# Another order of stages, evictions, solver steps and loads for the recurrence

## The chip, the cores and the metric

One core of one Trainium2 chip runs the whole program. The metric is device time in microseconds (us), the median of several executions; a profiled execution has its own time and is named as such.

## The reference, cut to what matters

Inputs r, k, v, w, a, b have shape (4 batches, 8 heads, 768 tokens, 40). For every batch and head a 40 x 40 state goes through 768 tokens:

```
y[t]  = r[t] . state
Sa    = state . a[t]
state = state * w[t] - outer(Sa, b[t]) + outer(v[t], k[t])
```

The result, as 3072 x 320, goes through a gated layer (x @ w_in to 2048 columns, a clipped square, @ w_out) and a second layer (the maximum of three products to 768 columns, @ w_out). All is float32; the dense products are made of high and low parts.

## The kernel before, in words

The recurrence is computed in chunks of 64 tokens. A group g (0 to 23) holds two chunks of each of two batches, and groups alternate between the two pairs of batches, so that the state which group g leaves is needed by group g+2 only. For each group there are nineteen small PE operations, each of 4 to 64 matmuls into one of five places in PSUM (`pair0` to `pair2`, `single0`, `single1`, chosen by the table `BANK`):

- the early ones, which need inputs alone: `w`, `a`, `b` (transposes), `dn` (transposes of the decay that DVE's `scan` made from w), `n` (the matrix of a triangular system);
- the late ones: `k`, `r`, `ak`, `g`, `gs`, `p`, `qt`, `z`, `vz`, `rr`, `st`, `ys`, `yt`, `xy`. `p` and `qt` complete the inverse of the triangular system, `gs` brings in the state, `z` solves, `xy` makes the outputs and the new state.

ACT and DVE evict each result (copy, or multiply by a mask), by the same name: ACT copies `w`, `b`, `r`, `k`, `p` (tile `low`), `gs` (tile `G`), `qt` (tile `invT`), `z`, `vz`, `st`, and squares two tiles for a bounds check (`rates`, `inverse`, L758). DVE does `scan` (L817), `dn` (a reciprocal, L825), `a`, `n`, `ak`, `bn`, `bk`, `rr`, `x`, `y`. POOL makes `kn` (L415) and `stT` (L405), and eliminates the 32 x 32 systems of up to four groups at once (a unit) in 30 steps of two operations (L450, L454) and a memset (L441); the first steps of unit 1 are made by DVE (L933, L937). SP carries systems to POOL's layout through DRAM (L303, L317, L322), the inverses back (L333, L348), loads v and r (L265) and stores y (L362). ACT's queue issues the loads of w, a, b and k (L268).

The order is written out by hand. `ORDER` gives, for each engine, one list of pairs (name, ahead): in stage s the engine works through the list and does each name for group s + ahead. `START` is a list for the stretch before stage 0, where the second number is a delay: in round i (0 to 19) the name is done for group i minus the delay, as long as that is below the lead (ahead in `ORDER`). `FINISH` takes the place of `ORDER` from stage 21 on. `sequence` turns the tables into the program of an engine. Waits for semaphores stand in each stage's function; an order changes which wait is met first, and never what is computed. An operation on PE also waits until the result that lay in its PSUM place before it has been evicted (`begin`).

`VECTOR_STEPS` says how many steps of unit 1 DVE takes, from round `VECTOR_FROM` of `START`. `FIRST_STEP` and `SOLVE_FROM`, `SOLVE_AT` say before which point POOL may not begin a unit. After stage 23 the dense layers run, with their own program; the first weights and inputs for them are prepared during stages 15 to 20 (`dense` in each list).

The functions that the change touches, and what calls them:

Of the kernel before, what the change touches and what calls it, by code (L numbers as in the profile page):

```python
# [8 lines left out]
ACT = mybir.ActivationFunctionType  # L9
# [35 lines left out]
def attention(nc, signals, w, a, b, k, r, v, xT, sysd, xtd, unsafe, early, y_stored, x, x1, w_in, win):  # L45
    with ExitStack() as ctx:
# [9 lines left out]
        def ring(name, n, shape, dt=F32):  # L56
# [50 lines left out]
            "PE": [("g", 0), ("p", 0), ("gs", 0), ("qt", 0), ("dn", 9), ("z", 0), ("ys", 0), ("w", 10), ("yt", 0),  # L107
                   ("vz", 0), ("k", 1), ("a", 9), ("r", 2), ("rr", 0), ("b", 9), ("ak", 1), ("st", -1), ("n", 9),
                   ("xy", 0)],
            "ACT": [("load w1", 10), ("load b0", 10), ("load b1", 9), ("load k0", 2), ("rates", 0), ("load k1", 2),  # L110
# [4 lines left out]
            "POOL": [("step", 0), ("step", 0), ("step", 0), ("step", 0), ("step", 0), ("stTc", -1), ("step", 0),  # L115
                     ("step", 0), ("total", -1), ("step", 0), ("step", 0), ("kn", 2)],
            "SP": [("load v0", 1), ("load r1", 2), ("solved", 1), ("system", 8), ("load r0", 2), ("unit", 8),
                   ("y", -1), ("inverse", 1), ("load v1", 2), ("dense", -1)],
        }
        FINISH = {  # L120
# [8 lines left out]
            "POOL": [("kn", 1), ("step", 0), ("step", 0), ("step", 0), ("step", 0), ("step", 0), ("step", 0),  # L129
                     ("step", 0), ("step", 0), ("step", 0), ("step", 0), ("stTc", 0), ("step", 0), ("total", -1)],  # L130
            "SP": [("solved", 2), ("system", -1), ("load v0", 2), ("dense", 11), ("load r0", 13), ("load r1", 10),
                   ("load v1", 3), ("inverse", 7), ("y", 3), ("unit", -1)],
        }
        START = {
# [1460 lines left out]
```

## Time and profile before

| | us |
|---|---|
| median of 3 runs | 1041.18 |
| lowest, highest | 1038.12, 1043.97 |
| the profiled execution, its own device time | 1043.04 |
| its span, first to last instruction | 1041.3 |
| before stage 0's `xy` is read | 97.2 |
| stages 1 to 14, each with early and late work | 204.8 |
| stages 15 to 20, late work alone | 81.5 |
| stages 21 to 23, the list `FINISH` | 37.5 |
| the dense layers | 620.3 |

The last five rows cut the span at the starts of DVE's operation `x` (L908), which reads the result of `xy` as soon as it is there: stage s is the time between two of them. PE is the busiest engine, and its busy time includes matmuls that the throttle slowed.

### The profile page before, as it was taken

How to read it: one execution, taken by the hardware profiler on the slowest of the kernel's cores; microseconds unless marked ns; L12 is line 12 of the kernel's file. 1: busy time of each engine (PE TensorE's matmuls, PEld its weight loads, DVE VectorE, ACT ScalarE, POOL GpSimd, SP SyncE). 2: the span in 40 equal slices, each digit the busy share in tenths (PEclk: the TensorE clock that was granted, in tenths of full speed). 3: DMA queues.
4: the chain of work that ended last, by engine and by line, in shares of the span. 5: the costliest groups of instructions: out<-in, count | busy, mean ns of one | idle time of the engine just before them, and what ended most of it. 6: DMA issues, size and time to landing. Idle time of an engine off the chain costs nothing.

```text
span 1041.3 us, 29777 instructions
## 1 busy us (share of the span) xinstructions
PE 957.6 (92%) x12330; PEld 803.1 (77%) x12330; DVE 509.7 (49%) x701; ACT 393.3 (38%) x719; POOL 456.2 (44%) x633
## 2 busy tenths in 40 slices
PE   5638998999998887998999999999999999999998
PEld 4527787788777676776888888888888888888887
DVE  8886665767552443796343324332433243324321
ACT  2214455555554455464233323322333143313321
POOL 4676876959688741242133213311331133123311
PEclk9967999999998899999999999999999999999999
DMA  5864656676645632462000100010001000100000
GB/s 94 140 114 84 122 98 132 109 139 106 130 80 116 115 64 40 138 182 69 1 26 1 31 1 26 0 30 0 25 0 30 0 25 0 30 0 26 1 0 26
DMA packets 242915, 61.27 MB, mean 59 GB/s; under 512 B 223728, under 2 KB 238832, under 8 KB 242800
## 3 DMA queue, kind: packets, MB, share of 16 engines
q1 hardware_dynamic: 147760, 44.86, 19.6%
q10 hardware_dynamic: 95040, 14.76, 8.8%
q8 instruction: 86, 1.41, 0.6%
q14 instruction: 29, 0.24, 0.1%
HBM read 44.89 MB, written 14.68 MB: 57 GB/s over the span
## 4 chain that ended last, share of the span: by engine, by line
PE 69%; DVE 8%; issue 7%; POOL 5%; ACT 4%; ACTq 4%; DMA 2%; SPq 2%; DVEq 0%; POOLq 0%
PE ring L1224 21%; PE acc L1224 17%; PE ring L1234 8%; PE acc L1290 4%; ACTq L268 3%; PE ring L1266 3%; PE single L487 3%; POOL sysX L454 2%; PE pair L522 2%; POOL prod L450 2%; PE pair L684 1%; PE pair L566 1%; PE pair L628 1%; PE single L587 1%; DVE rates L825 1%
## 5 line engine op out<-in xcount | busy, mean ns | idle before, releaser
L1412 POOL TENSOR_TENSOR hid_lo<-sq,hid_hi 128x512 fp32r<-128x512 f32 x132 | 173.4, 1314 | 444.6 <-ACT hid_hi L1351 444.6
L450 POOL TENSOR_TENSOR prod<-sysX 128x30 f32<-128x30 f32 (+14 forms) x193 | 102.2, 530 | 53.5 <-DMA sysX<-systems 34.5
L1463 DVE TENSOR_SCALAR clip<-ring 128x512 f32<-128x512 f32 x96 | 66.2, 689 | 116.6 <-PE ring L1234 113.9
L1351 ACT CAST hid_hi<-sq 128x512 fp32r<-128x512 f32 x132 | 82.1, 622 | 94.6 <-DVE sq L1469 72.6
L454 POOL TENSOR_TENSOR sysX<-sysX,prod 128x30 f32<-128x30 f32 (+14 forms) x193 | 106.4, 551 | 15.1
L1375 ACT ACTIVATE sq<-clip 128x512 f32<-128x512 f32 x96 | 60.7, 632 | 131.6 <-DVE clip L1463 129.6
L1469 DVE SCALAR_TENSOR_TENSOR sq<-clip,sq 128x512 f32<-128x512 f32 x96 | 70.3, 732 | 60.4 <-ACT sq L1375 60.4
L1494 DVE TENSOR_TENSOR sq<-ring,clip 128x512 f32<-128x512 f32 x36 | 24.9, 692 | 120.3 <-PE ring L1234 98.0
L1224 PE MATMUL acc<-hid_hi,wout_hi 128*128 128x512 f32 x192 | 75.8, 395 | 4.8 <-POOL hid_lo L1412 4.7
L1397 ACT COPY clip<-ring 128x512 f32<-128x512 f32 x36 | 21.2, 589 | 153.6 <-PE ring L1234 153.6
L1224 PE MATMUL ring<-x_hi,win_hi 128*128 128x512 f32 x192 | 75.0, 390 | 0.8 <-DVE settled L1566 0.8
L1224 PE MATMUL ring<-x_lo,win_hi 128*128 128x512 f32 x192 | 74.9, 390 | 0.0
L1224 PE MATMUL acc<-hid_lo,wout_hi 128*128 128x512 f32 x192 | 74.8, 390 | 0.0
L1224 PE MATMUL acc<-hid_hi,wout_lo 128*128 128x512 f32 x192 | 74.7, 389 | 0.0
L1224 PE MATMUL ring<-x_hi,win_lo 128*128 128x512 f32 x192 | 74.7, 389 | 0.0
L1224 PE MATMUL ring<-x_lo,wmax_hi 128*128 128x512 f32 x168 | 65.6, 390 | 0.0
L1224 PE MATMUL ring<-x_hi,wmax_hi 128*128 128x512 f32 x168 | 65.5, 390 | 0.0
L1224 PE MATMUL ring<-x_hi,wmax_lo 128*128 128x512 f32 x168 | 65.4, 389 | 0.0
L825 DVE RECIPROCAL rates<-pair 128x320 f32<-128x320 f32 x24 | 51.5, 2147 | 16.5 <-PE pair L532 16.5
L896 DVE TENSOR_TENSOR vz<-pair,pos 128x1024 f32<-128x1024 f32 x24 | 29.4, 1224 | 58.1 <-PE pair L566 57.8
L684 PE MATMUL pair<-vz,kb 128*64 128x128 f32 x768 | 47.3, 276 | 2.0 <-DVE vz L896 1.8
L1224 PEld LDWEIGHTS acc<-hid_hi,wout_hi 128*128 128x128 f32 x192 | 36.0, 188 | 15.8 <-POOL hid_lo L1412 8.5
(167 smaller groups left out, 2169.8 us busy)
## 6 DMA issues: line engine op xcount, KB each, us to landing
nat_k<-in_k_dram ACTq DMA_DIRECT2D x48, 80.0 KB, 3.5
vz<-in_v_dram SPq DMA_DIRECT2D x96, 40.0 KB
nat_r<-in_r_dram SPq DMA_DIRECT2D x96, 40.0 KB, 3.1
xT<-yT SPq DMA_DIRECT2D x96, 40.0 KB
out_dram<-res SPq DMA_DIRECT2D x24, 160.0 KB, 1.8
inverses_T<-sysX SPq DMA_DIRECT2D x7, 512.0 KB, 4.3
nat_w<-in_w_dram ACTq DMA_DIRECT2D x44, 80.0 KB
nat_a<-in_a_dram ACTq DMA_DIRECT2D x44, 80.0 KB
```

Of the source, the lines that this page charges most:

```text
L450: g_.tensor_tensor(some, X[:, 0:j, j:j + 1].to_broadcast([P, j, rest]), X[:, j:j + 1, j + 1:BLK].to_broadcast([P, j, rest]), ALU.mult)\
L454: g_.tensor_tensor(X[:, 0:j, j + 1:BLK], X[:, 0:j, j + 1:BLK], some, ALU.add)\
L684: last = nc.tensor.matmul(ps[rows(s), j, p * P:(p + 1) * P], kb[g % LATE][:, j, p, s, :], vz[g % NATS["v"]][:, :, j, s, p, :], start=False ...
L825: nc.vector.reciprocal(recip(g).rearrange("t (h e) -> t h e", h=H), bank_of["dn"][:, 0, :].rearrange("t (h e) -> t h e", h=H)[:, :, 0:D])\
L1224: mm = nc.tensor.matmul(to, left[p], right[q], start=first and i == 0, stop=last and i == 2)
L1234: mm = nc.tensor.matmul(to, t[:, 2, :], x[1][:, 2, :], start=False, stop=i == 1)
L1290: mm = nc.tensor.matmul(acc[2][:, :], wout[0][:, u, 2 * P:3 * P], t[:, :], start=u == 0 and j == 0, stop=u == T1 - 1 and j == 1)
L1351: nc.scalar.copy(hid[(u if u < T1 else u - T1) % HB][0][:, :], src).then_inc(hid_hi, 1)
L1375: nc.scalar.activation(sq[f % 2][:, :], clip[f % 2][:, :], ACT.Square, bias=0.5, scale=0.5).then_inc(squared, 1)
L1412: nc.gpsimd.tensor_tensor(hid[at % HB][1][:, :], sq[at % 2][:, :], f32(hid[at % HB][0][:, :]), ALU.subtract)\
L1463: nc.vector.tensor_scalar(clip[f % 2][:, :], ring[(f + 2) % 4][:, :], -1.0, None, ALU.max).then_inc(clipped, 1)
L1469: nc.vector.scalar_tensor_tensor(out=sq[f % 2][:, :], in0=clip[f % 2][:, :], scalar=1.0, in1=sq[f % 2][:, :], op0=ALU.max, op1=ALU.min)\
```

## The change

Only tables change: each engine's lists `ORDER`, `FINISH` and `START`, the PSUM places `BANK`, and four constants. Each name keeps its function, operands and waits. In words, the differences that the prediction speaks of:

- PE's `ORDER`: `a` and `w` now come between `qt` and `z`, `dn` behind `z`, `n` before `st`, and `r` and `b` behind `rr`. Leads of `w`, `dn`, `scan`, `b`, `bn` grow by one group, and `a`, `n` stay at 9.
- ACT's `ORDER`: before `p` stand now the loads a1, a0, w0, the check `rates` (two groups ahead), the loads k0 and b1, and the copies `r` and `b`; the loads b0, k1 and w1 come later, behind `gs`, `qt` and `vz`.
- DVE's `ORDER`: `n` before `bn` and `rr`, which is last.
- In `START` on ACT the copy of `w` stands behind that of `b`, and the copies of `r` have gone to stage 0; POOL's `kn` has gone there too.
- 19 instead of 17 steps of unit 1 are DVE's.
- `FINISH` on PE runs two stages interleaved (`vz`, `ys`, `rr`, `yt` and `xy` of a group one stage later).

```diff
         ORDER = {
-            "PE": [("g", 0), ("p", 0), ("gs", 0), ("qt", 0), ("dn", 9), ("z", 0), ("ys", 0), ("w", 10), ("yt", 0),
-                   ("vz", 0), ("k", 1), ("a", 9), ("r", 2), ("rr", 0), ("b", 9), ("ak", 1), ("st", -1), ("n", 9),
+            "PE": [("g", 0), ("p", 0), ("gs", 0), ("qt", 0), ("a", 9), ("w", 11), ("z", 0), ("dn", 10), ("ys", 0),
+                   ("k", 1), ("vz", 0), ("yt", 0), ("n", 9), ("st", -1), ("rr", 0), ("r", 2), ("b", 10), ("ak", 1),
                    ("xy", 0)],
-            "ACT": [("load w1", 10), ("load b0", 10), ("load b1", 9), ("load k0", 2), ("rates", 0), ("load k1", 2),
-                    ("p", 0), ("gs", 0), ("qt", 0), ("inverse", 0), ("z", 0), ("w", 10), ("vz", 0), ("r", 2),
-                    ("load w0", 11), ("k", 1), ("load a0", 10), ("b", 9), ("load a1", 11), ("st", -1), ("dense", -1)],
-            "DVE": [("ak", 0), ("inverse", 0), ("x", -1), ("scan", 9), ("y", -1), ("bk", 0), ("dn", 9), ("a", 9),
-                    ("bn", 9), ("dense", -1), ("rr", 0), ("n", 9)],
-            "POOL": [("step", 0), ("step", 0), ("step", 0), ("step", 0), ("step", 0), ("stTc", -1), ("step", 0),
-                     ("step", 0), ("total", -1), ("step", 0), ("step", 0), ("kn", 2)],
+            "ACT": [("load a0", 9), ("load w0", 11), ("rates", 2), ("load k0", 2), ("load b1", 10), ("r", 1),
+                    ("b", 9), ("p", 0), ("gs", 0), ("load b0", 10), ("qt", 0), ("load k1", 3), ("z", 0), ("w", 11),
+                    ("k", 1), ("vz", 0), ("load w1", 12), ("st", -1), ("dense", 0), ("inverse", 0), ("load a1", 10)],
+            "DVE": [("ak", 0), ("inverse", 0), ("x", -1), ("y", -1), ("scan", 10), ("a", 9), ("dense", 0), ("bk", 0),
+                    ("dn", 10), ("n", 9), ("bn", 10), ("rr", 0)],
+            "POOL": [("kn", 1), ("step", 0), ("step", 0), ("step", 0), ("stTc", -1), ("step", 0), ("total", -1),
+                     ("step", 0), ("step", 0), ("step", 0), ("step", 0), ("step", 0)],
...
         FINISH = {
...
+            "PE": [("g", 0), ("vz", -1), ("gs", 0), ("r", 1), ("ys", -1), ("rr", -1), ("p", 0), ("b", 12), ("a", 13),
+                   ("k", 1), ("yt", -1), ("w", -1), ("dn", 1), ("qt", 0), ("xy", -1), ("ak", 1), ("n", 2), ("z", 0),
+                   ("st", -1)],
...
         START = {
-            "PE": [("n", 7), ("a", 5), ("w", 4), ("r", 15), ("dn", 5), ("k", 19), ("ak", 19), ("b", 6)],
-            "ACT": [("w", 0), ("load w1", -1), ("b", 2), ("load a1", -1), ("load k0", 4), ("load a0", -1), ("r", 12),
-                    ("load w0", -2), ("load b0", 0), ("load k1", 12), ("k", 16), ("load b1", 0)],
-            "DVE": [("step", 0), ("a", 1), ("scan", 0), ("step", 0), ("dn", 1), ("n", 2), ("bn", 1)],
+            "PE": [("w", 3), ("n", 6), ("k", 17), ("r", 16), ("ak", 17), ("b", 5), ("dn", 4), ("a", 4)],
+            "ACT": [("load k1", 13), ("load b1", 4), ("load a1", 3), ("load w0", 1), ("load a0", 3), ("load k0", 5),
+                    ("load b0", 3), ("b", 5), ("w", 2), ("load w1", 0), ("k", 15)],
+            "DVE": [("n", 3), ("scan", 0), ("a", 2), ("step", 0), ("dn", 1), ("step", 0), ("bn", 1)],
...
-        VECTOR_STEPS, VECTOR_FROM = 17, 10
-        FIRST_STEP = {0: 0, 1: 203}
-        SOLVE_FROM, SOLVE_AT = [3, 3, 5, 4, 4, 4, 8], 0
+        VECTOR_STEPS, VECTOR_FROM = 19, 10
+        FIRST_STEP = {0: 0, 1: 1177}
+        SOLVE_FROM, SOLVE_AT = [3, 3, 5, 5, 5, 5, 8], 8
...
-        BANK = {"g": 1, "p": 4, "qt": 4, "dn": 0, "z": 1, "ys": 2, "w": 4, "vz": 1, "k": 0, "a": 3, "r": 4, "rr": 1,
-                "b": 4, "ak": 0, "st": 3, "n": 1}
+        BANK = {"g": 2, "p": 3, "qt": 3, "a": 1, "w": 4, "z": 0, "dn": 3, "ys": 1, "k": 2, "vz": 0, "n": 2, "st": 4,
+                "rr": 0, "r": 3, "b": 4, "ak": 2}
```

## Rows read from the trace of the kernel before

**Rows 1.** The page's first line.

```profile
span 1041.3 us, 29777 instructions
```

**Rows 2.** Busy time by stretch: length, then each engine, TensorE clock granted, DMA share, GB/s.

```profile
0.00:97.20 97.20, 56.21 (x918) 44.08 (x922) 79.28 (x106) 21.64 (x38) 62.96 (x129) 0.82 0.62 103
97.20:301.98 204.78, 192.26 (x5546) 163.17 (x5549) 134.74 (x168) 108.00 (x225) 150.34 (x251) 0.97 0.65 118
301.98:383.46 81.48, 69.30 (x2071) 58.54 (x2072) 31.50 (x47) 42.03 (x87) 64.92 (x115) 0.87 0.52 101
383.46:421.00 37.54, 28.75 (x982) 24.27 (x980) 14.38 (x25) 17.23 (x38) 4.57 (x7) 1.00 0.21 37
421.00:1041.30 620.30, 611.06 (x2832) 513.08 (x2832) 249.82 (x356) 204.39 (x331) 173.42 (x132) 1.00 0.09 28
```

**Rows 3.** The same for single stages (8 and 13).

```profile
201.30:215.48 14.18, 13.35 (x402) 11.38 (x405) 10.27 (x12) 7.58 (x16) 10.83 (x21) 1.00 0.63 117
...
272.25:288.30 16.05, 14.78 (x400) 12.48 (x404) 9.06 (x12) 8.45 (x18) 6.80 (x13) 0.89 0.73 149
```

**Rows 4.** PE's waits, 97 to 302 us: total us, times, longest.

```profile
PE single L587 <- ACT low L725: 8.8, 9, 1.7
```

**Rows 5.** Chain of waits, 97 to 302 us, shares by line.

```profile
by line: ACTq L268 16.4%; PE single L487 12.6%; PE pair L522 6.0%; issue 5.3%; PE pair L628 4.4%; PE pair L566 4.3%; ACT junk L758 4.2%; PE single L587 4.1%; PE pair L542 4.0%; PE pair L651 4.0%; PE pair L531 3.8%; PE pair L532 2.9%; PE sin
```

**Rows 6.** Timeline of ACT and its queue (start, length), and PE's `p`, stage 8.

```profile
198.77 0.43 ACT L751 COPY st<-single 128x320 f32<-128x320 f32 x1 [0.62 <-PE single L639]
199.42 2.18 ACTq L268 DMA_DIRECT2D nat_b<-in_b_dram  x2
201.64 0.66 ACTq L268 DMA_DIRECT2D nat_k<-in_k_dram  x1
202.42 0.90 ACT L758 ACTIVATE junk<-rates 128x840 bf16<-128x840 f32 x1 [3.23 <-issue]
...
203.32 0.35 ACT L725 COPY low<-single 128x256 f32<-128x256 f32 x1
...
201.81 0.69 PE L576 MATMUL single<-inv,early 32*32 32x32 f32 x32
```

**Rows 7.** Tile `nat_k`, loads of 80 KB: issue to landing.

```profile
DMA to landing us min/median/max: 2.5/3.5/6.4
```

**Rows 8.** Groups of PE operations, 97 to 302 us: busy us, mean ns, idle before.

```profile
L531 PE MATMUL pair<-ident,rates 128*128 128x128 f32 x56 | 14.8, 300 | 0.1
L532 PE MATMUL pair<-ident,rates 128*64 128x128 f32 x56 | 14.2, 289 | 0.0
...
L487 PE MATMUL single<-ident,nat_w 128*128 128x128 f32 x52 | 9.4, 309 | 0.0
```

**Rows 9.** Before 97 us: two of DVE's ten scans (timeline), its steps (groups).

```profile
36.82 1.50 DVE L817 TENSOR_TENSOR_SCAN rates<-wT,restart 128x520 f32<-128x520 f32 x1 [0.71 <-ACT wT L698]
42.68 1.38 DVE L817 TENSOR_TENSOR_SCAN rates<-wT,restart 128x520 f32<-128x520 f32 x1 [0.77 <-ACT wT L698]
...
L933 DVE TENSOR_TENSOR xsum<-sysX 128x238 f32<-128x238 f32 (+14 forms) x17 | 9.4, 554 | 0.5
L937 DVE TENSOR_TENSOR sysX<-sysX,xsum 128x238 f32<-128x238 f32 (+14 forms) x17 | 8.8, 517 | 0.6
```

**Rows 10.** Timeline around the first `p` (PE's second row).

```profile
73.81 0.59 ACT L719 COPY kT<-pair 128x512 f32<-128x512 f32 x1 [5.09 <-PE pair L510]
...
79.57 1.13 PE L599 MATMUL pair<-vz,ak 64*64 64x64 f32 x32 [3.98 <-DVE ak L852]
...
80.59 0.45 DVE L810 STREAM_TRANSPOSE inv<-invT 128x256 f32<-128x256 f32 x1 [1.08 <-DMA invT<-inverses_T]
...
81.09 1.06 PE L576 MATMUL single<-inv,early 32*32 32x32 f32 x32 [0.39 <-DVE inv L810]
```

**Rows 11.** Timeline of POOL: first and last instruction of the last unit.

```profile
327.17 0.24 POOL L450 TENSOR_TENSOR prod<-sysX 128x30 f32<-128x30 f32 x1
...
375.10 0.15 POOL L441 MEMSET sysX<- 128x32 f32 x1
```

More of the change, by code:

```diff
@@ L115, in attention @@
-            "POOL": [("step", 0), ("step", 0), ("step", 0), ("step", 0), ("step", 0), ("stTc", -1), ("step", 0),
-                     ("step", 0), ("total", -1), ("step", 0), ("step", 0), ("kn", 2)],
-            "SP": [("load v0", 1), ("load r1", 2), ("solved", 1), ("system", 8), ("load r0", 2), ("unit", 8),
-                   ("y", -1), ("inverse", 1), ("load v1", 2), ("dense", -1)],
+            "ACT": [("load a0", 9), ("load w0", 11), ("rates", 2), ("load k0", 2), ("load b1", 10), ("r", 1),
[4 rows of a table added]
@@ L119, in attention @@
+            "POOL": [("kn", 1), ("step", 0), ("step", 0), ("step", 0), ("stTc", -1), ("step", 0), ("total", -1),
+                     ("step", 0), ("step", 0), ("step", 0), ("step", 0), ("step", 0)],
+            "SP": [("load v1", 1), ("load v0", 1), ("system", 8), ("load r0", 2), ("solved", 1), ("load r1", 2),
+                   ("dense", -1), ("unit", 8), ("y", -1), ("inverse", 1)],
         }
         FINISH = {
[8 rows of a table removed]
-            "POOL": [("kn", 1), ("step", 0), ("step", 0), ("step", 0), ("step", 0), ("step", 0), ("step", 0),
-                     ("step", 0), ("step", 0), ("step", 0), ("step", 0), ("stTc", 0), ("step", 0), ("total", -1)],
@@ L131, in attention @@
-            "SP": [("solved", 2), ("system", -1), ("load v0", 2), ("dense", 11), ("load r0", 13), ("load r1", 10),
-                   ("load v1", 3), ("inverse", 7), ("y", 3), ("unit", -1)],
[8 rows of a table added]
+            "POOL": [("step", 0), ("step", 0), ("step", 0), ("step", 0), ("step", 0), ("step", 0), ("kn", 2),
+                     ("stTc", 10), ("step", 0), ("total", -1), ("step", 0), ("step", 0), ("step", 0), ("step", 0)],
+            "SP": [("load r0", 5), ("load r1", 4), ("solved", 4), ("unit", 13), ("load v0", 3), ("dense", 2),
+                   ("system", 5), ("load v1", 9), ("inverse", 8), ("y", 11)],
@@ L133, in attention @@
         }
         START = {
[4 rows of a table removed]
-            "POOL": [("kn", 9), ("step", 0), ("step", 0), ("step", 0), ("step", 0)],
-            "SP": [("system", 3), ("load v1", 5), ("unit", 3), ("load r0", 7)],
+            "PE": [("w", 3), ("n", 6), ("k", 17), ("r", 16), ("ak", 17), ("b", 5), ("dn", 4), ("a", 4)],
+            "ACT": [("load k1", 13), ("load b1", 4), ("load a1", 3), ("load w0", 1), ("load a0", 3), ("load k0", 5),
+                    ("load b0", 3), ("b", 5), ("w", 2), ("load w1", 0), ("k", 15)],
@@ L141, in attention @@
+            "DVE": [("n", 3), ("scan", 0), ("a", 2), ("step", 0), ("dn", 1), ("step", 0), ("bn", 1)],
+            "POOL": [("step", 0), ("step", 0), ("step", 0), ("step", 0), ("step", 0), ("step", 0), ("step", 0),
+                     ("step", 0)],
+            "SP": [("unit", 12), ("load r0", 13), ("load r1", 11), ("system", 11)],
         }
         START_LEN, FINISH_FROM = 20, 21
-        VECTOR_STEPS, VECTOR_FROM = 17, 10
-        FIRST_STEP = {0: 0, 1: 203}
-        SOLVE_FROM, SOLVE_AT = [3, 3, 5, 4, 4, 4, 8], 0
+        VECTOR_STEPS, VECTOR_FROM = 19, 10
```

13 rows, old and new, of the table FINISH are left out of this document.

## The prediction

> **What bounds the kernel now.** I read the page first, then the busy time cut by stretch. The span is 1041.3 us [rows 1]; the profiled execution took 1043.04 us, so 1.7 us lie around it. The dense layers take 620.3 us with PE busy for 611.1 [rows 2], and the change touches nothing there. What can move is the first 421 us, in four pieces [rows 2]:
>
> - Before stage 0's xy is read, 97.2 us: PE is busy 56 us, DVE 79.
> - Stages 1 to 14, 204.8 us, 14.6 each: PE busy 192.3. Only 12.5 us are idle, 0.9 a stage, so PE's own work is the bound, with a small wait in each stage. Three of these stages had a dip of the clock; the one of 16.05 us has a mean clock of 0.89 and 14.78 us of busy time, a clean one 14.18 and 13.35 [rows 3]. At half clock matmuls last longer, so such a dip costs about 1.4 us.
> - Stages 15 to 20, 81.5 us, 13.6 each: PE busy 69.3, clock 0.87.
> - Stages 21 to 23, 37.5 us: PE busy 28.8, idle 8.8.
>
> Then I read who makes PE wait in stages 1 to 14: nearly all of the matrix unit's wait is qt for ACT's copy of p, 8.8 us in 9 waits [rows 4]. Why is that copy late? The chain of waits gives ACT's queue (issuing loads) 16.4% of this stretch, more than any PE line [rows 5], and the timeline of stage 8 shows it: p ends at 202.50, but ACT is still issuing the two loads of b (2.18 us) and that of k, then squares the rates (0.90), and copies p only at 203.32 [rows 6]. ACT is not busy; it stands in the wrong place.
>
> **The change, part by part.**
>
> *ACT's order in stages 1 to 14.* In both orders five issues, a check of rates and the copy st stand between st's transposition and the copy of p. Before, PE had only n and xy of its stage left after st; the table now has rr, r, b, ak and xy. By the timeline ACT took 4.55 us from the start of st's copy to that of p's [rows 6]. PE's remaining work was about 3.8 us (n 0.6, xy 1.9, g and p 1.3), which gives the observed 0.8. Afterwards ACT also has the check of the inverse (0.8) and the copies of r and b (1.2), less the issues that run under a copy (about 0.9), so about 5.7 us; PE has about 6.0. ACT should just be in time. I take two thirds of the wait as removed: 6 us. Ends: all 12.5 idle us gone (with issues no longer stretched), or 16 us lost (see the slower rival).
>
> *Loads closer to their use.* a0 is now issued some 5.8 us before PE's a, and w0 5.4 us before w, in the same stage. A load of the same 80 KB lands after 3.5 us, at worst 6.4 [rows 7]. So it is free at the median, and now and then costs up to 1 us. Ends: 0 and 14; I take 1, within the 6.
>
> *Clock dips.* Three cost about 4 us. The two in-stage ones that I looked at followed a wait before qt of over 1 us. I take one or two of three as gone: 2 us. Ends: 0 and 4.
>
> *One group more ahead for w, dn and b.* PE does these three once less after stage 0 and once more before, where it idles. w is four transposes of 0.31, less overlap 0.6; dn is four pairs, about 1.0; b 0.6 [rows 8]. That takes 2.2 us from stages 13 and 14, off PE's bound.
>
> *Before stage 0, DVE.* One round (scan, dn, a, bn, n) takes 42.68 - 36.82 = 5.86 us, of which 0.77 is a wait for ACT's copy of w [rows 9], which stood behind loads of b that wait for DVE's own bn. In the new list the copy of w(i) comes behind loads two groups older, so this wait goes, about 5 us over nine rounds. A tenth group adds 5.1 us, and two more solver steps 2 x (0.55 + 0.52) = 2.1 [rows 9]. DVE is then ready about 2 us later, at 81, where the inverses arrive from DRAM at 80.6 [rows 10]: at most 1 us is exposed.
>
> *Before stage 0, ACT.* This one costs more. The copy of r(0) has gone behind three checks of rates, and r(1) now shares a PSUM place with r(0), and stands before ak(0) on PE. So ak(0) waits for r(1), r(1) for the copy of r(0), and that for the checks. From ACT's copy of k, which ended at 74.4 [rows 10]: two issues, the first mostly hidden, to 75.6; three checks of 0.90 plus 0.19 to 78.9; two issues, one partly hidden, and the copy of r to 79.7; then at half clock r(1) 1.2, ak 1.1, DVE's ak 0.7 and g 1.1 with hand-overs: p starts at 83.9, against 81.09 [rows 10]. That hides DVE's 1 us. I take 3 us lost; ends: 0 (if kn and k come earlier) and 7 (if the clock also returns a stage later).
>
> *Stages 15 to 20.* There the orders are nearly the same, once a and w have gone: z follows qt at once and waits for the copy of invT in both. 0, between 5 less and 5 more, since clock and POOL's solver decide. The last unit takes POOL 375.1 - 327.2 = 48 us [rows 11]; if PE gets faster and POOL doesn't, its slack shrinks: I estimate some 2 us left.
>
> *FINISH.* Two stages interleaved put g, gs and p of the next group into the gaps around z, vz, rr and xy. Of 8.8 idle us [rows 2] the last group's chain stays; I take 3 as gone. Ends: 6 gone, 2 lost.
>
> *The rest* (banks, kn at the front of a POOL stage, n before rr on DVE, SP's solved behind r0) moves work by less than the slack that it has: DVE is busy 134.7 of 204.8 us [rows 2]. If DVE were late, rr would hold xy; each 0.5 us would cost 7 in all.
>
> **Sum.** 3.0 - 6 - 2 - 2.2 - 0 - 3 = -10.2 us. Against the profiled execution's 1043.0 that gives 1032.8; the median of the runs is 1.9 below the profiled one, so I forecast 1031 us, own range 1024 to 1037.
>
> *A rule that speaks against it.* The largest term rests on the row that gives ACT's queue 16.4% of the chain [rows 5]. The Trainium skill, DMA: Bandwidth & Descriptors, section Issuing engines are not separate DMA queues, says that issuing on several engines saves only the sequencer's time for it, usually small beside the transfer. By this rule the place of an issue in ACT's list is worth little and the transfer itself counts; the sum without the 6 and the 2 would be -2.2 us, 1039. Here an issue is 0.6 to 1.1 us against 3.5 us of landing, but it stands in front of a copy that PE waits for, so I side with the row. The rule's case is the first rival.
>
> **The rivals.**
>
> - *The transfers bind, not their issue (no change).* The wait before qt becomes one before a or w, since both are loaded in the stage that uses them. For it: 6.4 us at worst against 5.4 to 5.8 available, and the DMA engines are busy 65% [rows 2, 7]. Against: the median. The 6 and 2 us are given back: 1043.0 - 2.2 - 1.9 = 1039. Chance 0.23.
> - *ACT becomes the bound at p (slower).* Two copies, r and b, stand ahead of p's, and p itself waits for r's copy, as they share a place. Where issues stretch as in stage 8 (2.18 us for two that take 1.3 unstretched), ACT comes after PE; it decides from about 0.3 us of stretch on. A stretch of 1.5 us a stage loses 1.2 more than now: 14 x 1.2 = 16.8, and nothing of the 6 and 2 comes: 1043.0 + 3 - 2.2 - 3 + 16.8 - 1.9 = 1055.7; at half of that 1047. For it: the idle time before the rates check was already spent issuing. Against: two of the eight issues have left the stretch before p. Chance 0.17.
> - *All of it (faster still).* No dips, FINISH gives 6, no cost before stage 0, the wait gone entirely: -9 - 4 - 2.2 - 6 = -21, 1020. Chance 0.13.
> - *POOL's last unit holds the end.* If it ends 4 us too late for p(22), the forecast becomes 1035. Chance 0.07.
>
> The forecast has 0.40.
>
> **How the numbers follow.** What can be told from no change is 0.5%, 5.2 us: faster is below 1036.0, slower above 1046.4. Faster: the forecast's 0.37, the third rival's 0.13, the fourth's 0.05, and 0.05 from the first: 0.60. Slower: most of the second, 0.15. Same: 0.25. The range that leaves out 0.2 is 1019 to 1047.
>
> **What would show it.** Right: the busy time of stages 1 to 12 unchanged at 13.3 to 13.4 us in clean stages, their length near 13.9; PE's wait for the copy of p down from 8.8 us to 3 or less; p(0) near 84; stages 21 to 23 near 34.5. Wrong: PE waiting for loads of a or w (first rival), or for ACT's copies of p or r at more than 9 us in sum (second), or a p(0) not after 82.

## The result and the profile after

Forecast 1031 us (range 1019 to 1047); measured: a median of 1036.2 us over 8 runs (1035.3 to 1043.6), against 1043.1 for the kernel before in the same job; the ratio is 0.9952, 95% interval 0.9931 to 0.9974. In a second job the same pair gave 1036.6 and 1042.6, ratio 0.9951 (0.9928 to 0.9973, 12 and 35 runs). So the change gains 5 us by the ratio, 6 to 7 by the medians. Sign and range were right, the size was about half of the forecast.

The first view is the busy time of the changed kernel, cut at the same events as [rows 2]. Columns: stretch and length, PE, PE's loads, DVE, ACT, POOL, TensorE clock granted, DMA share, GB/s.

```profile
0.00:103.47 103.47, 61.64 (x935) 50.09 (x938) 82.28 (x114) 25.40 (x46) 61.47 (x125) 0.82 0.61 101
103.47:299.74 196.27, 184.97 (x5530) 159.62 (x5534) 133.10 (x165) 104.56 (x221) 143.38 (x249) 1.00 0.66 121
299.74:379.98 80.24, 66.97 (x2070) 56.98 (x2073) 34.42 (x49) 40.84 (x87) 68.12 (x117) 0.91 0.52 106
379.98:413.43 33.45, 28.27 (x982) 24.22 (x982) 11.48 (x22) 15.08 (x34) 3.72 (x7) 1.00 0.19 35
```

Against [rows 2]: the prologue is 6.3 us longer, stages 1 to 14 are 8.5 shorter, stages 15 to 20 1.2 shorter; the last stages, cut at the start of the last y in both (420.4 us before), fall from 37.0 to 33.4.

How far is one profile to be trusted? I ran both kernels once more (e11 and e14 below). Their profiles, the same view, first of the changed kernel, then of the one before:

```profile
0.00:101.60 101.60, 57.97 (x932) 47.17 (x936) 83.23 (x113) 25.38 (x46) 61.08 (x125) 0.83 0.63 103
101.60:296.50 194.90, 185.40 (x5532) 160.57 (x5536) 133.89 (x166) 104.35 (x221) 144.56 (x250) 0.99 0.67 122
296.50:372.60 76.10, 64.87 (x2072) 55.16 (x2072) 34.49 (x50) 40.72 (x87) 67.05 (x116) 0.96 0.51 102
372.60:407.90 35.30, 29.89 (x982) 25.80 (x980) 12.37 (x22) 15.06 (x34) 3.80 (x7) 0.95 0.23 50
```

```profile
0.00:98.20 98.20, 58.58 (x920) 47.30 (x923) 78.82 (x107) 21.52 (x38) 62.13 (x127) 0.77 0.61 103
98.20:303.80 205.60, 192.40 (x5548) 163.76 (x5551) 134.15 (x169) 108.13 (x225) 149.56 (x254) 0.98 0.64 117
```

The kernel before repeats itself within 1 us in both stretches. The changed one has its first xy read at 101.6 instead of 103.5; ten more kernels with the same prologue had it at 101.5 to 103.7, nine of them by 102.2. Its stages 1 to 14 are also those of e10 and e12 below, whose edits touch later stages: there they took 197.5 and 198.2 us, so the four profiles span 194.9 to 198.2. Means of two profiles each: prologue 97.7 to 102.5 (+4.8), stages 1 to 14 205.2 to 195.6 (-9.6; -8.5 with the mean of the four, 196.7), stages 15 to 20 80.5 to 78.2 (-2.3), the rest 37.0 to 34.4 (-2.6). These add to -9.7, more than the medians say, because the second profile of the changed kernel (1030.57 us) is the fastest of its 12 runs. A profile's sum is good to some 5 us here; the ratio of many runs decides the size, the profiles only the place.

Now the waits that PE has in stages 1 to 14, where [rows 4] had 8.8 us for the copy of p (low). Columns: PE's operation and who released it, us in total, times, longest.

```profile
PE single L532 <- DVE rates L818: 3.5, 3, 1.6
PE pair L543 <- issue: 1.8, 3, 1.2
PE pair L629 <- issue: 1.7, 3, 0.7
PE single L577 <- ACT rT L709: 1.6, 4, 0.7
```

The wait for low is gone. In its place dn waits for DVE's scan, in stages 4 and 8 above all (15.05 us each), and p for the copy of r. The chain of waits from 103.5 to 299.7 us (before: [rows 5]) is led by others:

```profile
by line: SPq L266 32.1%; SPq L304 11.8%; SPq L349 11.6%; SPq L363 8.8%; POOL sysX L455 8.6%; issue 7.2%; POOL prod L451 6.8%; POOL kb L416 2.4%; POOL stT L406 1.1%; PE pair L685 1.0%; SPq L318 0.8%; PE single L488 0.7%; SPq L334 0.7%; PE pa
```

ACT's queue has left it, and SP's queue and POOL's solver fill most of it. But these shares don't repeat. The second profile of the same kernel (e11), from 104 to 300 us:

```profile
by line: POOL sysX L455 11.5%; issue 10.4%; POOL prod L451 9.3%; SPq L266 7.8%; PE pair L523 4.2%; SPq L304 4.0%; PE pair L685 3.9%; PE single L488 3.6%; ACTq L269 3.4%; POOL kb L416 3.3%; PE pair L543 3.2%; PE pair L652 3.2%; PE pair L629 
```

Summed over lines, SP's queue has 66% of the chain in the first and 15% in the second, POOL 19 and 26%, PE 7 and 40%; e10 and e12 have 41 and 53% for SP's queue. I read this as several waits that end nearly together, of which the chain takes the last. It says who is close to late, but a share of it tells two kernels apart only where it lies outside this spread.

### The profile page after: what moved, and what is told of

Same layout as the page of the kernel before. It is cut to its first block, busy times and chain, and to the rows that moved or that the text cites. A ratio compares the mean times of both kernels' runs of the same rounds, so it can differ in the third digit from the quotient of the medians.

```text
span 1034.5 us, 29780 instructions
## 1 busy us (share of the span) xinstructions
PE 953.1 (92%) x12330; PEld 803.8 (78%) x12330; DVE 512.3 (50%) x705; ACT 390.0 (38%) x719; POOL 450.6 (44%) x629
## 4 chain that ended last, share of the span: by engine, by line
PE 60%; SPq 17%; DVE 6%; issue 6%; POOL 4%; DMA 3%; ACT 2%; ACTq 2%; DVEq 0%; POOLq 0%
PE ring L1225 22%; PE acc L1225 17%; PE ring L1235 8%; SPq L266 8%; PE acc L1291 4%; PE ring L1267 3%; SPq L349 3%; SPq L304 2%; SPq L363 2%; POOL sysX L455 2%; ACTq L269 2%; POOL prod L451 1%; PE single L488 1%; PE pair L685 1%; DVE xsum L934 1%
## 5 line engine op out<-in xcount | busy, mean ns | idle before, releaser
L451 POOL TENSOR_TENSOR prod<-sysX 128x220 f32<-128x220 f32 (+14 forms) x191 | 98.2, 514 | 70.2 <-DMA sysX<-systems 51.1
L455 POOL TENSOR_TENSOR sysX<-sysX,prod 128x220 f32<-128x220 f32 (+14 forms) x191 | 111.9, 586 | 15.0
L826 DVE RECIPROCAL rates<-single 128x320 f32<-128x320 f32 x24 | 51.6, 2151 | 9.4 <-PE single L533 9.3
```

Source lines behind the costliest of these rows:

```text
L451: g_.tensor_tensor(some, X[:, 0:j, j:j + 1].to_broadcast([P, j, rest]), X[:, j:j + 1, j + 1:BLK].to_broadcast([P, j, rest]), ALU.mult)\
L455: g_.tensor_tensor(X[:, 0:j, j + 1:BLK], X[:, 0:j, j + 1:BLK], some, ALU.add)\
L826: nc.vector.reciprocal(recip(g).rearrange("t (h e) -> t h e", h=H), bank_of["dn"][:, 0, :].rearrange("t (h e) -> t h e", h=H)[:, :, 0:D])\
```

## The experiments

All ratios are to the kernel before in the same job. "E0" is the first xy read, where stage 0 ends; "stages" is the length of stages 1 to 14, of one profile for each experiment. The changed kernel has 0.9952 and 0.9951, E0 102.5, stages 195.6 (196.7 with e10 and e12). In the cuts of code "..." stands for what is left out.

### The prologue (e1, e3, e2)

**e1**: the lists of START for PE, ACT, DVE and POOL, and the steps, of the kernel before.

```
-            "DVE": [("n", 3), ("scan", 0), ("a", 2), ("step", 0), ("dn", 1), ("step", 0), ("bn", 1)],
+            "DVE": [("step", 0), ("a", 1), ("scan", 0), ("step", 0), ("dn", 1), ("n", 2), ("bn", 1)],
...
-        VECTOR_STEPS, VECTOR_FROM = 19, 10
+        VECTOR_STEPS, VECTOR_FROM = 17, 10
```

> The changed kernel with the prologue's lists of the kernel before for PE, ACT, DVE and POOL (and its 17 vector steps); the leads stay, so a tenth group of w, scan, dn, b and bn is still made ahead of stage 0. Theory A (the prologue's loss of 6.3 us is the tenth group on DVE, about 5.9 us a round, and two more vector steps): the first xy read comes at 101 to 103.5 us, time 1034 to 1036. Rival B (the loss is ACT's new order, with copies of b behind five load issues): at 97 to 99 us, time near 1031. In both the stages 1 to 14 stay at 196 us.

Measured: E0 98.2, time 1035.5, ratio 0.9919 (0.9881 to 0.9958), stages 201.1. Theory A falls, B has the prologue right, though not the stages and the time: a tenth group is made ahead, and still E0 is only 0.5 us later than the 97.7 of before. What the changed lists cost is in DVE's group n (own time, mean ns, then the idle time just before it) in the prologue, first of the kernel before, then of the changed one, then of e1:

```profile
L845 DVE TENSOR_TENSOR early<-pair,neg 128x512 f32<-128x512 f32 x10 | 6.5, 646 | 2.3 <-PE pair L542 2.3
```

```profile
L846 DVE TENSOR_TENSOR early<-pair,neg 128x512 f32<-128x512 f32 x10 | 6.9, 688 | 6.3 <-PE pair L543 6.1
```

```profile
L845 DVE TENSOR_TENSOR early<-pair,neg 128x512 f32<-128x512 f32 x10 | 6.4, 644 | 0.7 <-PE pair L542 0.5
```

DVE loses 6.3 us waiting for PE's n, and PE's n for ACT's copy of b. The wait for the copy of w went the other way, 0.9 us in the changed kernel and 4.2 in e1. All of DVE's waits from 10 us to its last solver step are 7.7 and 5.6 us in the two profiles of the changed kernel, and 4.2 in e1. The timeline of the changed kernel's ACT (start, length) shows what the copy of b stands behind: the copy of w, then issues in a row.

```profile
49.95 0.59 ACT L699 COPY wT<-single 128x512 f32<-128x512 f32 x1 [1.27 <-PE single L488]
...
50.60 0.65 ACTq L269 DMA_DIRECT2D nat_b<-in_b_dram  x1
51.29 0.65 ACTq L269 DMA_DIRECT2D nat_a<-in_a_dram  x1
51.98 0.65 ACTq L269 DMA_DIRECT2D nat_w<-in_w_dram  x1
52.67 0.64 ACTq L269 DMA_DIRECT2D nat_a<-in_a_dram  x1
53.35 0.65 ACTq L269 DMA_DIRECT2D nat_b<-in_b_dram  x1
```

But what e1 gained before stage 0 it lost in the stages, 201.1 us instead of 195.6, outside the four profiles of the changed kernel's stages. What costs them there stays open. In sum its time is not to be told from the changed kernel's.

**e3**: the obvious repair, the copies ahead of the issues.

```
-            "ACT": [("load k1", 13), ("load b1", 4), ..., ("load b0", 3), ("b", 5), ("w", 2), ("load w1", 0), ("k", 15)],
+            "ACT": [("b", 5), ("w", 2), ("load k1", 13), ("load b1", 4), ..., ("load b0", 3), ("load w1", 0), ("k", 15)],
```

> The changed kernel with ACT's prologue order changed alone: copies of b and w ahead of the loads in each round. Theory A (DVE's n waits 0.7 to 1.7 us a round for PE, which waits for ACT's copy of b behind five issues of 0.65 us): DVE's rounds fall from 5.9 to about 5 us, its vector steps end 4 to 6 us earlier and the first xy read comes at 99 to 101.5 us, where ACT's own chain of rates, r and k binds next; time 1031 to 1034. Rival B (the transfers behind these issues bind the rounds): no earlier than 103 us, time 1036.

Measured: E0 117.1, time 1052.5, ratio 1.0097 (1.0069 to 1.0124). Both theories miss. DVE's wait for n is down to 0.8 us, but bn now waits for its input:

```profile
L862 DVE TENSOR_TENSOR early<-nat_b,rates 128x320 f32<-128x320 f32 x11 | 6.4, 581 | 19.6 <-DMA nat_b<-in_b_dram 19.5
```

ACT stands at the copy of b until PE has transposed it, which needs DVE's bn of that group, and the loads for the next groups are issued only afterwards: a cycle of load, bn, transposition and copy. So both placements are wrong for opposite reasons; e1's list mixes copies and issues one or two at a time.

**e2**: one group less ahead, all else as changed. Besides the leads, b had to move on PE and ACT, and bn ahead of n on DVE.

```
-  PE  ... ("a", 9), ("w", 11), ("z", 0), ("dn", 10), ... ("n", 9), ... ("b", 10), ("ak", 1),
+  PE  ... ("a", 9), ("w", 10), ("z", 0), ("dn", 9), ... ("b", 9), ("n", 9), ... ("ak", 1),
```

> The changed kernel with the leads of w, scan, dn, b and bn (and w's loads) one less, as before, all other orders as changed. Theory A (tenth group costs one DVE round in the prologue, gives back 2.2 us of PE in the stages, and its lead makes scan wait for POOL's stT in stages 4, 8 and 12): first xy read at 97.5 us (-6), the waits of PE dn for DVE's scan gone (-3), stages +2.2: time 1029 to 1030. Rival B (the deep lead is what keeps the stages at 14.0 us): stages 1 to 14 go back toward 203 us, time 1037.

Measured: E0 102.0, stages 218.5, time 1058.5, ratio 1.0154 (1.0125 to 1.0182). Theory A is refuted for the prologue, which did not shorten by 6 us, and the stages are 23 us longer. DVE waits 30 us for n, 6.6 in the second profile of the changed kernel, and PE waits 9.8 us for bn and 9.5 for the copy of b, neither of which it waits for in the changed kernel. The row of DVE's n (own time, mean ns, idle before it):

```profile
L846 DVE TENSOR_TENSOR early<-pair,neg 128x512 f32<-128x512 f32 x14 | 9.7, 691 | 30.1 <-PE pair L543 30.1
```

dn, bn, b, its copy and n of one group now follow each other inside one stage. With the extra group of lead b's copy is a stage old when n uses it. That is confounded with the move of b that the edit needed, so e2 prices that chain, not the lead alone.

### ACT's order in the stages, the largest term (e15, e17)

**e15**: in the kernel before, only b's two loads go behind the copies of p, gs and qt.

```
-  ACT  ("load w1", 10), ("load b0", 10), ("load b1", 9), ("load k0", 2), ("rates", 0), ("load k1", 2), ("p", 0), ("gs", 0), ("qt", 0),
+  ACT  ("load w1", 10), ("load k0", 2), ("rates", 0), ("load k1", 2), ("p", 0), ("gs", 0), ("qt", 0), ("load b0", 10), ("load b1", 9),
```

> The kernel before with one edit: ACT's four... that is both loads of b moved from ahead of the copies of p, gs and qt to behind qt. Theory of the prediction (PE's waits for the copy of p, 8.8 us in stages 1 to 14, come from issues ahead of it in ACT's order, and the clock falls behind them): the waits shrink to under 3 us, stages 1 to 14 fall by 5 to 8 us to 197 to 200, time 1035 to 1038. Rival G (the issues only move: the same sequencer time is then ahead of z or w, or the stages are held by SP and POOL anyway): time within 2 us of before, the wait turned into another.

Measured: time 1041.7, ratio 0.9985 (0.9965 to 1.0006), stages 204.7 (205.2 before). PE's waits, 97 to 302 us:

```profile
PE single L487 <- DVE early L861: 3.8, 5, 1.2
PE pair L522 <- ACT vz L745: 2.7, 9, 0.5
PE single L587 <- issue: 2.1, 3, 1.1
PE single L576 <- DVE inv L810: 2.0, 1, 2.0
```

The 8.8 us of waits for low are gone, all of them, and PE waits instead for bn (L861; its load is later, and DVE waits 1.4 us for that load, before not at all), z's copy (L745) and the inverse: PE is busy 191.6 of 204.7 us, so 13.1 are idle, as before. Rival G holds.

**e17**: the opposite edit in the changed kernel: b0 and k1 back ahead of p.

```
-  ("b", 9), ("p", 0), ("gs", 0), ("load b0", 10), ("qt", 0), ("load k1", 3), ("z", 0),
+  ("b", 9), ("load b0", 10), ("load k1", 3), ("p", 0), ("gs", 0), ("qt", 0), ("z", 0),
```

> The changed kernel with the loads of b0 and k1 moved back ahead of the copies of p and gs, six issues ahead of p in all. Theory of the prediction (each stage's wait for the copy of p stops PE, and the clock falls behind some of them): the waits for low come back, 5 to 9 us over stages 1 to 14, which take 202 to 205 us; time 1041 to 1043. Rival G (as in e15: the wait changes its place, PE's pace does not): stages 195 to 200, time 1035 to 1038.

Measured: stages 198.1, waits for low 2.1 us, time 1040.0, ratio 0.9966 (0.9943 to 0.9990) against 0.9951: 1.5 us, with the intervals overlapping. The two experiments put the order of ACT's loads at about 1.5 us each, not at 6, and neither is told from nothing.

### What holds the stages at 14 us (e4, e5, e7, e9, e13)

**e4**: POOL scales the state two solver steps earlier.

```
-  ("kn", 1), ("step", 0), ("step", 0), ("step", 0), ("stTc", -1), ("step", 0), ("total", -1),
+  ("kn", 1), ("step", 0), ("stTc", -1), ("step", 0), ("step", 0), ("step", 0), ("total", -1),
```

> The changed kernel with POOL's scaled state (stTc) behind one solver step instead of three. Theory A (scan waits for it because the rates ring holds 11 groups and the scan leads by 10): the delay from x to stT in stages 4, 8 and 12 falls from 3.6, 3.6 and 2.5 to about 1 us, the stages of 15.05 fall to about 13.5, time 1032 to 1033.5. Rival B (POOL is full there, and the steps put behind it make kn and the unit's end late by the same): stages of about 15 stay, time 1036 to 1037.

Measured: time 1042.4, ratio 0.9994 (0.9968 to 1.0019), stages 201.2: slower than the changed kernel. x to stT in stages 4, 8 and 12 became 2.9, 2.8 and 1.2 us, not 1, and units 2 to 4 took 49 to 50 us from POOL's first step to the diagonal (the memset that ends a unit), instead of 47 to 50.

**e5**: DVE scales the state, behind y and ahead of the scan; POOL has 0.74 us a stage less, DVE 0.57 more.

```
-  DVE  ... ("x", -1), ("y", -1), ("scan", 10), ...
+  DVE  ... ("x", -1), ("y", -1), ("stTc", -1), ("scan", 10), ...
```

> The changed kernel with the scaled state (stTc) made by DVE behind y instead of by POOL. Theory C (the stages' pace is set by the loop of a solver unit: n of its last group, stores and reload by SP, 30 steps on POOL, stores and reload of the inverses, 73 us from n(13) to the load of inverse(10), to be made in some 5.3 stages, so 13.8 us each): POOL's stretch from first step to diagonal falls by about 3.5 us in units 2 to 4 (48.0, 49.8, 46.9 us in the changed kernel), stages 1 to 14 from 196 to about 190 us, time 1029 to 1032. Rival D (PE with its local waits sets the pace, POOL only at scan in stages 4 and 8): only the 3 us of dn's waits go, less what DVE's extra 0.5 us a stage costs: 1033 to 1037.

Measured: units 2 to 4 take 44.4, 44.8 and 44.4 us, as theory C wanted; but time 1038.3, ratio 0.9943 (0.9912 to 0.9974), stages 201.2. dn no longer waits for the scan (3.5 us before the edit), but PE waits 3.6 us for the inverse instead. Where POOL's relief went stands in the timeline of SP's queue: POOL's unit was ready at 210.1 us, and its store (inverses_T) was issued at 219.5, behind a dozen loads and stores. The edit also puts 8 us of work on DVE in these stages, which it doesn't separate from the relief.

```profile
206.03 2.88 SPq L363 DMA_DIRECT2D xT<-yT  x3
209.08 2.98 SPq L349 DMA_DIRECT2D invT<-inverses_T  x4
212.11 2.59 SPq L266 DMA_DIRECT2D vz<-in_v_dram  x4
214.79 3.26 SPq L304 DMA_DIRECT2D systems<-early  x4
218.10 1.26 SPq L266 DMA_DIRECT2D nat_r<-in_r_dram  x2
219.46 0.55 SPq L334 DMA_DIRECT2D inverses_T<-sysX  x1
```

**e9**: SP relieved instead; half of v's and r's loads are left out for groups 3 to 14.

```
-                    for s in range(2):
+                    for s in range(2 if g < 3 or g > 14 else 1):
...
```

> The changed kernel, with every second of the loads of v and r left out for groups 3 to 14 (half of the heads keep the values of an earlier group): four issues of about 0.8 us less on SP a stage, 13 to about 9.8 us of a stage of 14. Theory E (SP's queue is the bound of the stages: its issues fill 156 of 170 us in stages 2 to 13, and solved units wait in it for up to 9 us behind other issues): stages 1 to 14 fall from 196 to 202 us toward PE's own 13.3 a stage, about 188 to 190, time 1028 to 1031. Rival D (local waits between PE, DVE and ACT): unchanged within 2 us.

Measured: SP issues for 115 us of stages 2 to 13 (171 us) instead of 156 of 170, and y's store is issued 0.2 us after y on average instead of 2.8 and 2.2 in the two profiles of the changed kernel. Time 1035.3, ratio 0.9925 (0.9903 to 0.9947), stages 198.1: theory E alone falls. POOL leads the chain with 45% over its lines, more than the 19 and 26% without the edit:

```profile
by line: POOL sysX L455 20.2%; POOL prod L451 16.0%; issue 9.0%; SPq L266 6.1%; POOL kb L416 5.5%; PE pair L685 4.8%; PE single L488 3.3%; PE pair L523 3.0%; SPq L349 2.8%; PE pair L567 2.8%; PE pair L543 2.8%; SPq L304 2.5%; POOL stT L406 
```

**e13**: both edits together.

> Two edits of the changed kernel together: every second load of v and r left out for groups 3 to 14 (half of the heads keep older values), and the scaled state made by DVE. Theory F (SP's queue and POOL's solver are two loops of nearly the same length, each near 14 us a stage, so that relieving one gives nothing): stages 1 to 14 fall from 195 to 201 us to 186 to 190, near PE's own 13.3, time 1024 to 1029. Rival D (neither binds; PE, DVE and ACT wait for each other locally): 194 to 200 us as with either alone, time 1034 to 1038.

Measured: time 1033.1, ratio 0.9924 (0.9895 to 0.9953), stages 193.7. PE has 83% of the chain, and SP and POOL nothing, which no profile of the changed kernel comes near; the granted clock is at its upper level throughout:

```profile
by line: PE pair L678 9.9%; issue 8.0%; PE single L481 7.8%; PE pair L516 7.4%; PE pair L536 7.1%; PE pair L560 5.6%; PE pair L645 5.5%; PE pair L622 5.1%; PE single L581 4.8%; PE single L570 4.7%; ACTq L269 4.6%; PE pair L609 4.6%; PE sing
```

```profile
101.50:295.20 193.70, 183.57 (x5528) 159.15 (x5528) 139.91 (x179) 104.14 (x221) 140.28 (x243) 1.00 0.61 113
```

The place is as theory F said, the price is not: with both relieved, the stages are only 2 us shorter than the changed kernel's 195.6 (3 than 196.7), not 6 to 10, and that in the fastest of six runs (1028.2 us). PE's own 183.6 us are the floor, and of the 10 idle us above it 6.5 are waits that the profile puts down to nothing it shows ("issue"). So SP and POOL together held the stages back by some 2 to 3 us, as far as one profile shows.

**e7**: POOL burdened instead: two needless multiplies of 128x120 a stage.

```
+            def extra(g):
+                if g < 15:
+                    g_.tensor_tensor(xtra[:, :], ident[:, 0:120], ident[:, 0:120], ALU.mult).then_inc(xtra_made, 1)
...
```

> The changed kernel with two needless multiplies of 128x120 on POOL in each of the stages up to 14, about 0.9 us a stage in all, one ahead of kn, one ahead of stTc. Theory C: each unit's diagonal comes 3.6 us later, and over three units the end of stage 14 some 8 to 11 us: time 1044 to 1048. Rival D: POOL is late only at the waits of scan in stages 4, 8 and 12: +1 to +3 us, 1037 to 1039.

Measured: time 1043.8, ratio 1.0010 (0.9977 to 1.0042), stages 206.4: +11 in the profile, +6 by the ratio, for 28 multiplies of 0.39 us, 11 us in all. Theory C has the size of the stages, its time was 0 to 4 us too long; but the place is rival D's. Stages 4, 8 and 12 took 16.3, 18.3 and 18.9 us (15.1, 15.1 and 13.9 in the first profile of the changed kernel, 15.3, 15.1 and 16.0 in the second), the others changed little. dn's wait for the scan, which waits for the scaled state because the ring of rates holds 11 groups and the scan leads by 10, went from 3.5 us to

```profile
PE single L540 <- DVE rates L826: 9.6, 6, 3.2
```

Of the 11 us, 6.6 are more idle time of PE and 3 more busy time, with two dips of the clock, one of them long, where the changed kernel had none and one short one. So POOL had little slack: between half (by the ratio) and nearly all (by the profile) of the burden is paid, and relief (e5) brings nothing. One of the two multiplies stands right ahead of the scaled state, so e7 doesn't separate a late unit from a state that is late within the stage.

### SP's list (e6, e18), ACT's queue (e12), combinations (e8, e16)

**e6**: a unit's reload ahead of the solved store.

```
-  SP  ... ("load r0", 2), ("solved", 1), ("load r1", 2), ("dense", -1), ("unit", 8), ...
+  SP  ... ("load r0", 2), ("unit", 8), ("solved", 1), ("load r1", 2), ("dense", -1), ...
```

> The changed kernel with SP's reload of a unit's systems moved ahead of the store of the solved unit and of one r load. Theory C: the reload is issued about 2 us earlier (3.5 to 4.5 us behind the last system store now), POOL's first step with it, at about 1 us later for the solved store: E14 (the end of stage 14) 299.7 to about 297, time 1033 to 1035. Rival D: no change, 1036.

Measured: 1045.2, ratio 1.0001 (0.9972 to 1.0031), stages 202.2. The reload followed its last system store after 2.1 us in unit 2, instead of 3.9 in the second profile of the changed kernel, but from the diagonal to the solved store units 1 to 4 now took 2.6, 4.3, 2.8 and 5.0 us instead of 1.8, 0.2, 1.1 and 1.6. Both theories miss: it lost 5 us, where at best 3 of gain were expected.

**e18**: SP's whole list of the stages of the kernel before.

```
-  SP  ("load v1", 1), ("load v0", 1), ("system", 8), ("load r0", 2), ("solved", 1), ("load r1", 2), ("dense", -1), ("unit", 8), ("y", -1), ("inverse", 1)
+  SP  ("load v0", 1), ("load r1", 2), ("solved", 1), ("system", 8), ("load r0", 2), ("unit", 8), ("y", -1), ("inverse", 1), ("load v1", 2), ("dense", -1)
```

> The changed kernel with SP's list of the stages of the kernel before: solved third and ahead of the system stores, v1 last with lead 2. Prediction (inside the slack): no change, 1034 to 1038. Rival H (SP's queue is full and its order decides what is late): the system stores and r loads wait behind solved in stages 1, 5, 9 and 13, the stages lengthen by 3 us or more: 1040 or more; if it is shorter than 1033, the change of SP's order was itself a loss.

Measured: 1051.8, ratio 1.0082 (1.0052 to 1.0113), but stages 1 to 14 take 197.9: no loss there. It is all in stages 17 and 19, 20.4 and 21.0 us. The chain of waits of stage 17 (start, length):

```profile
324.83 3.80 DMA x<-xT
...
331.21 0.48 ACT rT L709
...
331.83 1.06 PE single L577 x32
```

SP loads x for the dense layers last in its list again, but the changed ACT copies it early in its own (`("dense", 0)` behind st), so r's copy waits behind it, and p for r: 6.3 us here, 12.5 in the two stages. That is a clash of one old list with one new, no price of SP's order. In stages 1 to 14 neither order can be told better.

**e12**: v's loads of groups 15 and later are issued by ACT, behind z.

```
-  ("load k1", 3), ("z", 0), ("w", 11),
+  ("load k1", 3), ("z", 0), ("load v0", 1), ("load v1", 1), ("w", 11),
```

> The changed kernel with v's loads of groups 15 and later issued by ACT, behind z, instead of SP (four issues a stage; ACT has few there). Theory E (SP's queue makes the inverse of group 16 late: DVE waited 4.0 us for it in stage 15, and TensorE's clock fell behind it): stage 15 falls from 15.0 to 13 us, the dip of 10 us behind it goes; stages 15 to 20 80.3 to 76 to 77 us, time 1032 to 1033. Rival D: the loads behind z come late, or ACT's copies behind them: 80 us or more.

Measured: 1048.0, ratio 1.0054 (1.0026 to 1.0081), stages 15 to 20 86.5 us instead of 78.2. Rival D. The stall of 4 us that I had meant to cure was an accident of one profile (stage 15: 13.1 us in the second), and the cure cost more: the copies of k and vz wait behind the issues.

```profile
348.12 3.30 ACTq L266 DMA_DIRECT2D vz<-in_v_dram  x3
351.51 0.59 ACT L720 COPY kT<-pair 128x512 f32<-128x512 f32 x1 [3.16 <-issue]
351.99 1.02 ACT L714 COPY vzT<-pair 128x1024 f32<-128x1024 f32 x1
```

PE waited 11.5 us for vzT from 300 to 404 us, and not at all in the second profile of the changed kernel from 297 to 388.

**e8**: e1, e5 and e6 together.

> Three edits of the changed kernel together: the prologue's lists and 17 vector steps of the kernel before (first experiment), the scaled state on DVE, the unit's reload ahead of the solved store. Theory C: the stages start at 98 us, POOL begins unit 2 at about 104 instead of 111 us and needs 3.5 us less for each unit, and PE's own 13.4 us a stage become the bound: end of stage 14 at 286 to 290 us, time 1022 to 1026. Rival D: the prologue's 5 us are lost again in the stages, as in the first experiment: 1033 to 1036.

Measured: 1042.4, ratio 0.9973 (0.9947 to 0.9999), stages 207.0. Both theories were too fast.

**e16**: the same without e6's edit.

> The changed kernel with the prologue's lists and 17 vector steps of the kernel before and the scaled state on DVE, SP's order left as changed. Theory F: SP still binds the stages, so the end of stage 14 stays at 296 to 302 us and the time near 1033 to 1036. Rival (what the eighth experiment lost came from the reload ahead of the solved store alone): end of stage 14 at 290 to 293, time 1026 to 1029.

Measured: 1035.8, ratio 0.9920 (0.9887 to 0.9953), stages 201.6, within what theory F gave. SP's queue has 71% of the chain, but 66% and 15% in the two profiles of the changed kernel, so that proves nothing. e1 and e16 are ahead of the changed kernel's 0.9951 by 3 us, but the intervals overlap; I can't call them faster than it.

### The last stages, and the two kernels once more (e10, e11, e14)

**e10**: the lists of FINISH of the kernel before, with r kept ahead of p.

```
-  FINISH  PE  ("g", 0), ("vz", -1), ("gs", 0), ("r", 1), ("ys", -1), ("rr", -1), ("p", 0), ...
+  FINISH  PE  ("r", 1), ("p", 0), ("a", 5), ("b", 2), ("g", 0), ("qt", 0), ("gs", 0), ("n", 2), ("z", 0), ...
```

> The changed kernel with the lists of the last stages (from 21) of the kernel before, only the transposition and copy of r kept one stage ahead, ahead of p, as the new stages need it. By the prediction's term the last stages take 3 us more (stages 21 to the start of the last y 33.4 to 36.5 or 37 us), time 1039 to 1040; by its rival (all of these 3 us comes from banks and leads) they stay at 33.4.

Measured: 1047.3, ratio 1.0045 (1.0016 to 1.0073); stage 20's end to the last y 42.2 us, against 34.4 and, in the kernel before, 37.0. 5 us of it belong to the mixture (stage 22 takes 17.9 us; 13.7 in the kernel before). It shows that the end depends on these lists, not that they are worth 3 us.

> The changed kernel itself once more, for the spread of one profile: if the first xy read (103.5 us in its profile) comes at 101.7 to 102.0 as in four kernels with the same prologue, and the stages 1 to 14 take 199 to 202 instead of 196 us, then a profile's split between the two is uncertain by some 2 to 5 us, and the gain of the stages was 3 to 5 us, not 8.5.

> The kernel before itself once more, for the spread of one profile: the first xy read at 97.2 us within 1 us, stages 1 to 14 within 204.8 plus or minus 4 us; the copies of p wait in each dip again, though at other places.

Measured: as told at the start. e11's prologue was as expected, but its stages took 194.9 us, where 199 to 202 was expected: the gain of the stages is real. e14 gave 1040.5, ratio 0.9981 (0.9956 to 1.0007) to itself, so a difference of 0.2% is not resolved here.

## Why the prediction was right and wrong

- **Bound and total.** "PE's own work is the bound, with a small wait in each stage" holds; the first 12 stages take 14.1 and 14.0 us, forecast 13.9. Sign and range hold; -10.2 was too much. A part of the miss is no step of the kernel: 1031 took off 1.9 us more because the median of three runs, 1041.18, lay below the profiled execution. Over 8 runs that median is 1043.07, so the 1.9 had no ground; with it gone the forecast is 1033 against 1036.2.
- **ACT's order, -6: the step that failed.** The mechanism was seen rightly (wait for low 8.8 us to none), its value was not. I took the removed wait as removed time. In the profile after, idle PE time in stages 1 to 14 is 196.3 - 185.0 = 11.3 us, and 9.5 in the second, against 12.5 and 13.2: 1 to 4 us less, not 6. (With e10 and e12, 11.2 and 13.2, the mean is 11.3, 1.6 less.) e15 removes the same wait alone and gains 1.5 us, which can't be told from nothing. The rule of the Trainium skill that I set aside (DMA: Bandwidth & Descriptors, section Issuing engines are not separate DMA queues) gave -2.2 us where I gave -10.2; measured were -5.0 by the ratio and -6.8 by the medians, so it is neither clearly nearer nor clearly farther. For its reason, that the transfer counts and not the place of its issue, e15 speaks in part: of the new waits 3.8 us are for bn, whose load now comes later, but 2.7 are for z's copy, ahead of which ACT now issues these loads. e12, where three issues in a row kept the copies of k and vz back by 3 us, goes against it.
- **Clock dips, -2: too small.** Both profiles of the kernel before have three dips to the lower level of the granted clock (1.2 of 2.4 GHz) in stages 1 to 14, the changed kernel none and one (e12 and e10, with the same stages, none and one). A stage with a dip has PE busy for 14.8 to 15.3 us against about 13.5, so this gives some 3.5 us by my estimate. PE's busy time fell by more, from 192.3 to 185.2 us, 7 us: 2.2 are the group moved ahead, and the other 1.5 or so come from stages without a dip, which fell from 13.5 to 13.3 us; no run shows why. Together they offset part of the failed term; the stages' sum of -9.6 looks like the predicted -10.2, for another reason. Which of the changed orders spares the dips I didn't isolate. ACT's loads alone (e15) don't: there one long dip in stage 2, with PE busy for 15.6 us, takes the place of the three; PE's and DVE's lists with their banks and leads remain. Nor is it PE's idle time alone: e2 had no dip with 25.6 us idle, e7 two with 17.9.
- **Prologue, +3: measured +4.8.** The sum for DVE failed here. It had 5 us of waits for wT going, 5.1 for a tenth group and 2.1 for two more solver steps coming, and DVE ready at 81. From 10 us to DVE's last solver step, as means of two profiles each, the wait for wT fell by only 2.9 us, and one for n grew by 3.2, behind ACT's row of issues, which the prediction did not look at. The tenth group is there, with 4.9 us more of busy time; e1's lists absorb it in the waits, so that E0 moves by 0.5 us. The two steps cost nothing: 18.2 us for 19, 18.1 for 17. So the last step ended at 85.8 and 84.5 us. p(0) followed it by 1.7 us, at 87.5 and 86.2 and not at 83.9: it hung on DVE, and not on ACT's copy of r(0), where the prediction had it.
- **"Moves work by less than its slack".** For SP's list right in stages 1 to 14 (e18), for POOL wrong: I counted DVE's slack and not POOL's, of which e7 shows little.
- **The slower rival.** Its "two of the eight issues have left the stretch before p" contradicts the five issues that the prediction counts there in both orders; five is right. The wait for the copy of r, 1.6 and 2.8 us, is what came of it.
- **FINISH, -3:** measured -2.6. **Stages 15 to 20, 0:** -2.3, inside the ends given.
- **Why all of this gives 5 and not 10 us** by the medians stays partly open: the two profiles of the changed kernel stand at its median and at its fastest run, so their means flatter it by about 3 us.

## What to carry to other kernels

A wait that is short, frequent and on the critical engine is worth its length only if nothing else is late by nearly as much. Before pricing it, ask of each other queue when its next item would be late; in e15 bn and z's copy were late by 0.3 to 0.8 us a time on average, and together with two rarer waits they took up all that the removed one gave. Test slack by adding work as well as by taking it away: e7 paid 6 to 11 us for 11 us of work on POOL, where e5, which took 10 us off it and put 8 on DVE, gained nothing. And take two profiles of each kernel before telling stretches apart, and before reading who owns the chain of waits: its shares moved from 66 to 15% with no change of the code.

## What the runs showed of the hardware

- The same issue has no fixed length: loads of v by SP took 0.60 us at least, 0.75 on average and 1.66 at most in stages 2 to 13 of the changed kernel, those of r 0.60, 0.85 and 2.09. What stretches them isn't shown: r's took 0.94 us on average when they started during an issue of ACT's queue and 0.81 otherwise, but 0.79 and 0.78 in the second profile, and 0.69 and 0.80 in e5. SP's issues fill 156 of these 170 us; each kind at its shortest, they would take 106.
- A profile's shares of the chain of waits and its dips of the clock change from one execution to the next: with the same stages 1 to 14, SP's queue had 66, 15, 41 and 53% (the changed kernel, e11, e10, e12), and the dips were none, one, one and none.
- Runs of one kernel in one job spread over 3 to 15 us (12 runs of e5: 1031.4 to 1046.8), with no change of the code.
